# Diagonal blocks of chunks 0 and 1 taken from whole Gram products in four banks

**Profile.** The page is one execution under the profiler, slowest core; times in us unless marked ns, Lnnn a source line. Parts: engine busy times, 40 slices in busy tenths (PEclk is TensorE's granted clock), DMA queues, the critical chain, the costliest instruction groups (busy, mean ns, idle before and its releaser), DMA issues.

```text
span 1001.2 us, 24457 instructions
## 1 busy us (share of the span) xinstructions
PE 962.9 (96%) x10472; PEld 801.8 (80%) x10472; DVE 733.9 (73%) x1122; ACT 516.5 (52%) x848; POOL 332.9 (33%) x417
## 2 busy tenths in 40 slices
PE   3779999999999999999999999999999999999998
PEld 3668787888888888888788888888888888888897
DVE  4978876878687778864755668868768778687775
ACT  3555654663546465445635536545555455554543
POOL 2079748802950692187001694100101001001000
PEclk8669989999999999999999999999999999999999
DMA  9304113102210310011006211000102002010011
GB/s 216 60 27 104 33 50 66 48 1 42 59 33 18 66 49 2 19 34 48 17 3 208 86 54 63 1 0 20 44 1 64 1 10 55 0 30 4 1 32 32
DMA packets 110683, 42.57 MB, mean 43 GB/s; under 512 B 89040, under 2 KB 105936, under 8 KB 110576
## 3 DMA queue, kind: packets, MB, share of 16 engines
q1 hardware_dynamic: 105984, 39.73, 15.9%
q10 hardware_dynamic: 4592, 1.28, 0.6%
HBM read 31.56 MB, written 9.44 MB: 41 GB/s over the span
## 4 chain that ended last, share of the span: by engine, by line
PE 78%; DVE 13%; POOL 5%; issue 2%; ACT 1%; DMA 0%; SPq 0%; DVEq 0%; POOLq 0%
PE wide L1827 12%; PE bank L1827 10%; PE wide L1805 8%; PE wide L1807 8%; PE wide L1806 8%; PE wide L1834 6%; PE bank L1834 5%; PE bank L1807 4%; PE bank L1806 4%; PE bank L1805 4%; POOL inv L553 3%; DVE blk L1004 3%; POOL blk L550 2%; PE bank L1373 2%; DVE g_hi L1324 1%
## 5 line engine op out<-in xcount | busy, mean ns | idle before, releaser
L1805 PE MATMUL wide<-x_hi,wi_hi 128*128 128x512 f32 x408 | 163.6, 401 | 0.5 <-DVE x_lo L1046 0.5
L1326 DVE TENSOR_TENSOR g_lo<-tmp,g_hi 128x512 fp32r<-128x512 f32 x192 | 155.7, 811 | 6.6
L1806 PE MATMUL wide<-x_lo,wi_hi 128*128 128x512 f32 x408 | 159.8, 392 | 0.0
L1807 PE MATMUL wide<-x_hi,wi_lo 128*128 128x512 f32 x408 | 159.8, 392 | 0.0
L911 ACT ACTIVATE tmp<-wide 128x512 f32<-128x512 f32 x88 | 52.6, 598 | 148.9 <-PE wide L1807 146.4
L553 POOL TENSOR_TENSOR inv<-inv,blk 128x31 f32<-128x31 f32 (+15 forms) x155 | 120.9, 780 | 12.2
L1827 PE MATMUL wide<-g_hi,wo_hi 128*128 128x512 f32 x304 | 118.8, 391 | 0.0
L1827 PE MATMUL wide<-g_hi,wo_lo 128*128 128x512 f32 x304 | 118.5, 390 | 0.0
L1324 DVE CAST g_hi<-tmp 128x512 fp32r<-128x512 f32 x192 | 101.7, 530 | 19.5
L590 POOL TENSOR_TENSOR x_lo<-x_raw,x_hi 128x1536 fp32r<-128x1536 f32 x6 | 23.2, 3859 | 269.2 <-ACT x_hi L622 269.2
L1307 DVE TENSOR_SCALAR tmp<-tmp 128x512 f32<-128x512 f32 x96 | 54.5, 568 | 73.4 <-ACT tmp L902 73.4
(11 more groups left out here) (200 smaller groups left out, 1972.8 us busy)
## 6 DMA issues: line engine op xcount, KB each, us to landing
stage<-in_moe_w_in SPq DMA_DIRECT2D x32, 192.0 KB, 3.1
stage<-in_moe_w_out SPq DMA_DIRECT2D x8, 768.0 KB, 5.2
qn<-in_q SPq DMA_DIRECT2D x24, 192.0 KB
x_t<-x_res SPq DMA_DIRECT2D x6, 768.0 KB, 3.4
x_raw<-x_t SPq DMA_DIRECT2D x6, 768.0 KB, 4.9
res_v<-in_v SPq DMA_DIRECT2D x22, 192.0 KB, 3.6
out_x<-res SPq DMA_DIRECT2D x160, 24.0 KB, 1.5
kn<-in_k SPq DMA_DIRECT2D x32, 96.0 KB, 3.0
```

The costliest lines, as they stand in the source:

```text
L1326: nc.vector.tensor_tensor(lo, g, hi.bitcast(FP32), ALU.subtract).then_inc(g_ready, 1)
L1805: mm(dst, wi_hi[:, ft, kt, :], hi[:, kt, :], start=(kt == 0), stop=False)
L1806: mm(dst, wi_hi[:, ft, kt, :], lo[:, kt, :], start=False, stop=False)
L1807: last = mm(dst, wi_lo[:, ft, kt, :], hi[:, kt, :], start=False, stop=(kt == KT - 1))
```

**Starting point.**

| what | value |
|---|---|
| median of 3 runs | 1003.43 us (1002.41 to 1004.1) |
| the profiled execution's own time | 1003.1 us |
| span in the profile | 1001.2 us |
| granted TensorE clock over the span | 0.976 |
| PE busy | 962.9 us, 96% |
| DVE busy | 733.9 us, 73% |
| ACT busy | 516.5 us, 52% |
| POOL busy | 332.9 us, 33% |
| chain that ended last | PE 78%, DVE 13%, POOL 5%, issue 2%, ACT 1% |

**Computes.**

```python
def _attn_ref(q, k, v, beta):
    k_n = k / (np.linalg.norm(k, axis=-1, keepdims=True) + 1e-06)
    for t in range(S):
        y[:, :, t] = np.einsum('bhd,bhde->bhe', q[:, :, t], state)
        v_old = np.einsum('bhde,bhd->bhe', state, kt)
        state = state + bt[:, :, :, None] * np.einsum('bhd,bhe->bhde', kt, vt - v_old)

def reference(**kwargs):
    x = np.ascontiguousarray(attn_out.transpose(0, 2, 1, 3)).reshape(B * S, H * D)
    x = _moe_ref(x=x, **moe_kwargs)       # softplus(x @ w_in) @ w_out
    return _moe2_ref(x=x, **moe2_kwargs)  # h = x @ w_in; (h * cos(h)) @ w_out
```

**Change tried.** For chunks 0 and 1 the 32x32 products are gone. The whole Gram product of each step is made once, early (`early_gram`), both steps together in banks 1 to 4. For the lower rows the diagonal block stands 32 columns further to the right than for the upper rows, so ScalarE copies it to the left inside the bank (`move_blocks`; for the last quarter of chunk 0 VectorE does it), over a part that is not needed. Then one VectorE transpose reads all the diagonal blocks out of the four banks, and ScalarE takes the upper right blocks from the same banks. The later whole products of chunk 1 (one at the end of `first`, one in tile 0) go. In tile 0 the outer merge stands one half step later, VectorE takes its second half (`take_last_outer`) where ScalarE took both, and the Gram product of the next chunk comes behind the state's update. In tile 4 VectorE's steps of the last chunk's inverse stand up to one half step earlier, and VectorE again takes the second half of the outer merge.

```diff
-FIRST = (..., "V1", "YT0", "S1")
+FIRST = (..., "V1", "YT0")
...
-    wide = [ps("wide0", 2)]
...
+    quad = ps("quad", 4)
+    bank += [quad[:, 512 * i:512 * i + 512] for i in range(4)] + [ps(f"bank{i}", 1) for i in (5, 6, 7)]
...
+    def gram_bank(s, o):
+        return bank[1 + 2 * o + s]
     def first_out(s, o):
-        return acc[1 + o] if s else bank[4 + o]
+        return gram_bank(1 - s, o)
+    def grams(c, s):
+        return 2 * c + (1 - s if c else s) + 1
+    def column(rows, s, o, t):
+        return gram_bank(s, o)[rows, :].rearrange("p (a t i) -> p t a i", t=2, i=BLK)[:, t, :, :]
...
     # ScalarE
+        def take_upper(c, s):
+            act.wait_ge(blocks_filled, 2 * grams(c, s))
             for o in range(2):
                 for h in range(2):
                     part = slice(C * h, C * h + BLK)
                     last = copy(aT[part, fill_of(c, s), o::2, BLK:C],
+                                gram_bank(s, o)[part, :].rearrange("p (a t) -> p a t", t=C)[:, :, BLK:C])
+            last.then_inc(upper_set, 1)
+        def move_blocks(c, s, h):
+            rows = slice(C * h + BLK, C * h + C)
+            for o in range(2):
+                act.wait_ge(blocks_filled, 2 * grams(c, s) - 1 + o)
+                copy(column(rows, s, o, 0), column(rows, s, o, 1)).then_inc(blocks_moved, 1)
...
         def begin():
...
-            take_upper(0, 0, "S0")
-            take_upper(0, 1, "S1")
+            move_blocks(0, 0, 0)
+            move_blocks(0, 0, 1)
+            move_blocks(0, 1, 0)
+            act.wait_ge(blk_set, blocks_until(0))
+            take_upper(0, 0)
+            take_upper(0, 1)
         def first():
...
             take_transposes(0, "Q1", qT)
+            for h in range(2):
+                move_blocks(1, 1, h)
+            take_upper(1, 1)
...
             take_transposes(1, "T0", knT[:, fill_of(1, 0)])
+            for h in range(2):
+                move_blocks(1, 0, h)
...
             square(2)
+            act.wait_ge(filled, cid(0, "V0", 1) + 1)
+            act.wait_ge(blk_set, blocks_until(1))
+            take_upper(1, 0)
             high_weights(2)
...
             take_late_x()
-            take_upper(1, 1, "S1")
         def attention_1():
...
-            take_upper(1, 0, "S0")
...
+            yield
             take_outer(1, 0)
-            take_outer(1, 1)
...
     # VectorE
         def take_diagonal(c):
             turn_beta(c)
-            dve.wait_ge(blocks_filled, 4 * c + 4)
+            if c == 0:
+                dve.wait_ge(blocks_filled, 2 * grams(0, 1))
+                rows = slice(C + BLK, 2 * C)
+                for o in range(2):
+                    nc.vector.tensor_copy(column(rows, 1, o, 0), column(rows, 1, o, 1)).then_inc(blocks_moved, 1)
+            dve.wait_ge(blocks_moved, 8 * c + 8)
+            if c:
+                dve.wait_ge(upper_set, grams(1, 1))
             nc.vector.transpose(blocks_of(c)[:, :, :].rearrange("p i (x o) -> p i x o", o=2),
-                                wide[c][:, :].rearrange("p (o x i) -> p i x o", o=2, i=BLK)).then_inc(blk_set, 1)
+                                quad[:, :].rearrange("p (o x t i) -> p t i x o", o=2, t=2, i=BLK)[:, 0, :, :, :]).then_inc(blk_set, 1)
+        def take_last_outer(c):
+            n = cid(c, "F1", 1)
+            dve.wait_ge(filled, n + 1)
+            for h in range(2):
+                for o in range(2):
+                    at = C * (h ^ 1) + BLK * o
+                    last = nc.vector.tensor_scalar(aT[C * h:C * h + BLK, fill_of(c, 1), o::2, BLK:C],
+                                                   place(n)[at:at + BLK, :].rearrange("p (u c) -> p u c", c=BLK)[:, o::2, :],
+                                                   -1.0, None, ALU.mult)
+            last.then_inc(taken[slot(n)], 1)
...
     # VectorE, attention_1 (tile 0)
+            take_last_outer(1)
+            yield
             take_delta(1, 0, "V0")
+            yield
+            take_state(1, 0, "SN0")
             yield
             take_s(2, 0, "S0")
             take_blocks(2, 0)
-            yield
-            take_state(1, 0, "SN0")
-            yield
             take_blocks(2, 1)
...
     # VectorE, attention(c)
-            if after:
-                turn_solved(c)
+            turn_solved(c)
+            yield
+            scale_inverse(c)
+            yield
+            turn_inverse(c)
+            yield
+            yield
+            take_inner(c, 0)
+            yield
+            take_inner(c, 1)
             yield
             if not after:
-                turn_solved(c)
-            scale_inverse(c)
-            yield
-            if after:
-                turn_inverse(c)
...
+                take_last_outer(c)
...
     # TensorE
-        def diagonal_gram(c, s):
...
-                        for t in range(2):
-                            at = key_half(h, o).start + BLK * t
-                            keys = knT[Q2 * o:Q2 * o + D, fill_of(c, s), a, at:at + BLK]
-                            out_at, col = C * h + BLK * t, 512 * o + (PAIRS * s + a) * BLK
-                            last = mm(wide[c][out_at:out_at + BLK, col:col + BLK], keys, keys, start=True, stop=True)
+        def early_gram(c, s):
+            await_pair(pe, cid(c, "T1" if s else "T0"))
+            pe.wait_ge(beta_taken, 6)
+            if c:
+                pe.wait_ge(blk_set, blocks_until(0))
+                pe.wait_ge(upper_set, grams(0, 1))
             for a in range(PAIRS):
                 for o in range(2):
                     for h in range(2):
+                        keys = knT[Q2 * o:Q2 * o + D, fill_of(c, s), a, key_half(h, o)]
+                        last = mm(gram_bank(s, o)[C * h:C * h + C, a * C:a * C + C], keys, keys, start=True, stop=True)
...
         def begin():
...
             for s in range(2):
-                diagonal_gram(0, s)
-            for s in range(2):
-                gram(0, s)
+                early_gram(0, s)
         def first():
...
-            diagonal_gram(1, 1)
+            early_gram(1, 1)
...
-            diagonal_gram(1, 0)
+            early_gram(1, 0)
...
-            on_deltas(bank[4:6], pT, delta_0, out_filled)
+            pe.wait_ge(upper_set, grams(1, 1))
+            on_deltas([first_out(0, o) for o in range(2)], pT, delta_0, out_filled)
             solve_values(0, 1, "V1")
-            on_deltas(acc[1:3], query_cross, delta_0, out_filled, final=False)
+            pe.wait_ge(upper_set, grams(1, 0))
+            on_deltas([first_out(1, o) for o in range(2)], query_cross, delta_0, out_filled, final=False)
...
-            gram(1, 1)
         def attention_1():
...
-            gram(1, 0)
...
             yield
+            yield
             merge_outer(1, (0, 1))
             yield
+            solve_values(1, 0, "V0")
+            yield
+            add_to_state(1, 0, "SN0")
             gram(2, 0)
-            solve_values(1, 0, "V0")
-            yield
-            yield
-            add_to_state(1, 0, "SN0")
```

More of the change, by code:

```diff
@@ L52 @@
 FIRST = ("Q0", "P0", "K1", "T1", "Q1", "P1", "X1", "T0", ("M1", 0), ("M1", 1), ("F1", 0), "V0", ("F1", 1), "KS1",
-         "V1", "YT0", "S1")
-ORDER_1 = ("Q0", "S0", "KS0", "P0", "T1", "S1", "T0", "M1", "F1", "S0", "V0", "SN0", "KS1", "Y0", "V1", "Q1", "SN1", "P1",
+         "V1", "YT0")
+ORDER_1 = ("Q0", "KS0", "P0", "T1", "S1", "T0", "M1", "F1", "V0", "SN0", "S0", "KS1", "Y0", "V1", "Q1", "SN1", "P1",
            "YT0", "Y1", "YT1", "KS0")
@@ L69, in place_contents @@
         CONTENT[c, job, i] = len(CONTENT)
-for _job in FRONT:
+for _job in FRONT[:2]:
     place_contents(0, _job)
@@ L86 @@
     for _at, _job in enumerate(ORDER_1 if _c == 1 else ORDER):
-        if _job not in FRONT and _job not in AHEAD or _c == 1 and _at < 3:
+        if _job not in FRONT and _job not in AHEAD or _c == 1 and _at < 2:
             place_contents(_c, _job)
@@ L90 @@
                 lend(1, _job, LENT_1[_job])
-            elif _job in LENT and (_c, _job) not in ((1, "P0"), (1, "M1"), (NCH - 1, "M1")):
+            elif _job in LENT and (_c, _job) not in ((1, "P0"), (1, "M1"), (1, "V0")):
                 lend(_c, _job, LENT[_job])
@@ L222, in build @@
     bank = [ps("bank0", 1)]
-    wide = [ps("wide0", 2)]
-    bank += [wide[0][:, 0:512], wide[0][:, 512:1024], ps("bank3", 1)]
-    wide.append(ps("wide1", 2))
-    bank += [wide[1][:, 0:512], wide[1][:, 512:1024], ps("bank6", 1), ps("bank7", 1)]
+    quad = ps("quad", 4)
+    bank += [quad[:, 512 * i:512 * i + 512] for i in range(4)] + [ps(f"bank{i}", 1) for i in (5, 6, 7)]
     acc = bank[0:4]
@@ L240, in build @@
     const_step, consts_set, zeroed, blanked = sem("const_step"), sem("consts_set"), sem("zeroed"), sem("blanked")
-    blocks_filled, scores_masked = sem("blocks_filled"), sem("scores_masked")
+    blocks_filled, scores_masked, blocks_moved, upper_set = (
+        sem("blocks_filled"), sem("scores_masked"), sem("blocks_moved"), sem("upper_set"))
```

(47 more changed lines are left out.)

**After the run.** Faster: a run takes 0.59% less time than it did.

| | before | after |
|---|---|---|
| median of four runs | 1003.12 us | 997.0 us (995.17 to 997.15) |
| ratio, 95% interval | | 0.9941 (0.9924 to 0.9958) |
| span in the profile | 1001.2 us | 994.6 us |
| granted TensorE clock over the span | 0.976 | 0.979 |
| instructions of PE (matmuls) | 10472 | 9960 |

The change made the kernel 6.1 us faster. The 512 matmuls that went are those of the 32x32 blocks; the whole Gram products are as many as before, but those of chunk 1 have moved from the end of the start and from tile 0 into the time of VectorE's solve.

The account below looks back on a forecast made before the run. Ahead of tile 0 the chain through VectorE's transpose and solve bounds, later TensorE's work, waits and clock. Gains of 2.0 + 1.8 + 2.2 - 0.5 + 1.0 = 6.5 us gave 997.0 us, range 993.0 to 1001.5.

Parts of the forecast that it names:

- tile 0's term: Tile 0's new layout: shorter outer merge wait and held clock, less a solve wait, 3.5 us gained.
- The start: Ahead of tile 0: whole products end before the gap, transpose near 20.5 us, 2.0 us off the path.
- The Gram product taken out of tile 0: Tile 0's second Gram product, 1.16 us, goes; given nothing, as the inner merge waits for GpSimd's inverse.
- The outer merge of tile 0: One half step more before the merge covers most of the 2.2 us wait and the clock's fall: 1.8 and 2.2 us.
- The price of the new layout: Tile 0: about 0.5 us lost to a solve that waits for VectorE's half of the outer merge.
- Tile 4: Tile 4's wait, like that at tile 0's outer merge, is shortened: 1.0 us gained.
- The way to the other side: TensorE, early, waits over 2 us at tile 0's inner merge or solve, clock down longer: 1006 us; slower 0.09.

**Why the prediction was right, and which terms of it were not.**

The kernel became 6.1 us faster (997.0 us, ratio 0.9941, 0.9924 to 0.9958), and 6.5 us had been forecast: 2.0 us at the start, 3.5 us by tile 0's new layout, 1.0 us in tile 4. Set against the one trace of the kernel before the terms fit: the changed trace gains 1.8 us up to the 8th layer product, 4.0 us in tile 0 behind it and 0.8 us in tile 4. But the runs that take the change apart do not give tile 0's term to its new layout, and the stops that came with the change were not foreseen. The closeness of the total is in part luck.

**The main cause** is the early whole Gram products, which let the solve of chunk 0 and GpSimd's substitution for chunk 1 start earlier. With them and the removal of the 32x32 and late Gram products alone, tiles 0 and 4 laid out as before, the kernel took 999.06 us against 1002.07 us (ratio 0.9972, 0.9958 to 0.9986): 3.0 us, half of the gain. In its trace tile 0's outer merge starts 2.0 us earlier (122.84 us for 124.84 us), and some 2.1 us more come behind it, where the clock did not fall. With tile 4's new layout on top it took 998.8 us against 1002.27 us (ratio 0.9963). Tile 0's new layout is the rest, about 2.2 us as the step from 0.9963 to 0.9941; the intervals overlap, so its size is not settled. On its own, in the kernel before, the new tile 0 brought nothing (1002.1 us, ratio 0.9995, 0.998 to 1.001).

**The start: right in size, wrong in its path.** The prediction had the diagonal blocks' transpose start at 20.5 us, 2.0 us earlier, behind TensorE's products and ScalarE's six moves. It started at 20.67 us, 1.9 us earlier, behind VectorE's own key scaling (17.93 us, 1.76 us long) and its own two moves (0.80 us); ScalarE's moves had ended at 19.8 us. These microseconds did not reach tile 0's first product: it started 1.4 us earlier, behind a wait of 1.93 us for VectorE, part of which the removed last Gram product had filled, with the clock at half for 3.4 us (1.2 GHz, 74.6 to 78.0 us), and the first product's low half came only 0.3 us earlier. They came back 35 us later. GpSimd's substitution for chunk 1 had started 2 us earlier as well, VectorE took its inverse at 108.77 us instead of 110.59 us, and the 8th layer product, which follows it, came 1.8 us earlier (118.49 us for 120.29 us).

**The Gram product taken out of tile 0: nothing by itself, as forecast.** The prediction gave its 1.16 us no worth, because the inner merge waits for the inverse. TensorE did reach that merge 0.9 us earlier (113.73 us for 114.62 us), and the merge no longer followed VectorE at once: VectorE's work for it had ended at 112.8 us. But the 8th product gained what the inverse gained, 1.8 us each. In two other traces it was 2.0 us each and 2.1 us each, whether the 6th product had come 1.1 or 2.7 us earlier. So up to here the start's earlier inverse is the whole gain.

**The outer merge of tile 0: the step that failed.** The prediction took 1.8 us for the wait and 2.2 us for the fall of the clock behind it, less 0.5 us for a new wait, and gave all of it to the new layout. In the one trace of before this was there: the wait was 2.2 us and 6.8 us ran at half speed behind it. But the new layout alone, in the kernel before, took 1002.1 us against 1002.27 us, and with the old layout put back into the changed kernel it took 998.8 us against 997.0 us: 0.2 and 1.8 us, not 3.5 us. One reason is that the early Gram products alone already had a shorter wait, 1.8 us, with the clock at 1.00 behind it, so a part of this term did not belong to the new layout. The other is the price of the layout, below. Nor is the fall's worth settled: the kernel before with that wait filled by nine idle matmuls, and the clock held, took 1000.77 us against 1002.27 us, 1.5 us, and 1.1 us by the ratio of 0.9989 (0.9978 to 1.0), where its trace had gained 3.4 us by tile 3 and then lost 1.5 us to a fall in tile 4. The Trainium skill, "TensorE: Matmul & The Clock Gate", section "What's actually happening", says that the number of slow matmuls at the start of one kernel varies from run to run. No run here shows one kernel twice, but the traces fit: behind the same 1.3 us wait in tile 4 the clock fell in two traces (0.61 and 0.76 of full speed in 490 to 494 us) and not in two others.

**The price of the new layout: too small.** The prediction had 0.5 us for a solve that waits. That wait did not appear in tile 0; instead TensorE stood 1.3 us without a wait that shows. With the new tile 0 alone this was 2.2 us and 3.4 us at half clock behind it, and with idle matmuls at the start of the changed kernel 3.9 us and 3.4 us. It is TensorE's own instruction fetch held up by the loads of v and of the last weights: with these loads started 3.5 us later the fetch started at 132.0 us instead of 134.5 us, the gap was gone, and TensorE worked through the burst. The loads are not early because of the new layout (128.54 us with it and 128.49 us without it, given the early Gram products), but the fetch is late because of it: without it the fetch had started at 128.4 us, ahead of the burst. The total time did not fall with the gap (997.86 us, against 997.0 us), as the next inverse, in tile 1, held TensorE instead. The Trainium skill, "Runtime: NRT & Kernel Launch", section "Instruction fetch mechanics", says that the instructions come in blocks of 16 KB by a DMA queue of the sequencer's own and that crossing a block is mostly hidden. The packets of 16 KB are in these traces, and between 76 and 182 us no crossing shows as more than 0.4 us except behind such a burst (1.3 to 3.9 us).

**Tile 4: right.** 1.0 us was forecast for the earlier inverse, without a row for its size, and the traces show 0.8 us: the 1.3 us wait at the outer merge gone, 0.5 us at the solve new. In executions where the clock fell behind the old wait it is worth up to 1.5 us more.

**The way to the other side**, early waits at the inner merge and a longer fall of the clock, did not come. Its parts did elsewhere: the fall at the start of tile 0, and the gap at 136 us. With the start filled by idle matmuls the gap was 3.9 us with a fall of the clock behind it, and the kernel was back at 1001.16 us.

What stays open is how often the clock falls behind each wait in the kernel before, and so how the 6.1 us divide between work, waits and clock.

**What to carry to other kernels.**

A gain on an early chain is worth what arrives at the next place where two chains meet, here GpSimd's inverse against TensorE's layer products; follow both to that place before adding terms. One profile shows one execution: before a fall of the clock is put into a sum, fill the wait in front of it, time the result, and look in its trace for falls elsewhere. A kernel that moves small matmuls and loads about should be looked at for gaps with no releaser beside a full DMA, and such a gap is worth removing only if no other engine's chain is right behind it.

**What the runs showed of the hardware.**

- TensorE's instruction fetch can be held up by data. It fell due at 132.3 us in a burst of loads (DMA shares of 0.93 to 1.02), its packet started at 134.5 us as the burst ended, and TensorE stood until 136.8 us. Such gaps were 1.3, 2.2 and 3.9 us in three traces; with the fetch ahead of the burst there was none.
- Removing work from TensorE can cost clock. With the Gram product gone from the end of the start, a 0.5 us wait became 1.93 us, and 3.4 us ran at 1.2 GHz behind it. With idle matmuls in its place the clock stayed at 1.00 and the first layer product came 1.9 us earlier, but it did so too in one trace without them, behind a wait of 2.10 us.
- Waits of like length do not always have this price: after 2.10 us at the start of tile 0 the clock stayed at full level in one trace, after 1.93, 2.2 and 2.5 us there it fell in three.
- ScalarE copied 32x256 elements inside a PSUM bank in 0.32 us and from PSUM to SBUF in 0.39 us; VectorE's transpose of 128x1024 took 1.26 us from four banks with gaps, as from two banks without.
